# Reordering VectorE's work between experts, keeping the gated block in PSUM, and splitting the last gated block by 128 tokens

## The diff under test

`lower_tokens(i + 1)` moves from behind the loop over chunks to between the gating and the lowering of chunk 11. The gated product is written back into the bank of `b` instead of into `ga`, and both parts of `gs2` are made from there. For the last expert alone, chunk 11 is gated, rounded and lowered in three pieces of 128 tokens (all three gatings first, results in `ga`), with one count of each semaphore per piece, and the last two products are interleaved by token tile.

```diff
+        def gate_bank(c):
+            return ring[2 * (c % 2) + 1][:, 0:CAP]
...
+            def last_gates():
+                c, made_before = FFC - 1, E * FFC - 1
+                for t in range(CT):
+                    dve.tensor_tensor(ga[:, c % 2, t * P:t * P + P], ga[:, c % 2, t * P:t * P + P],
+                                      gate_bank(c)[:, t * P:t * P + P], ALU.mult).then_inc(g_ready, 1)
+                for t in range(CT):
+                    dve.wait_ge(gs_hi, made_before + t + 1)
+                    dve.tensor_tensor(gs2[:, c % 2, 1, t * P:t * P + P], ga[:, c % 2, t * P:t * P + P],
+                                      gs2[:, c % 2, 0, t * P:t * P + P].bitcast(F32), ALU.subtract).then_inc(gs_lo, 1)
...
-                    dve.tensor_tensor(ga[:, c % 2, :], ga[:, c % 2, :], ring[2 * (c % 2) + 1][:, 0:CAP],
-                                      ALU.mult).then_inc(g_ready, 1)
+                    if not more and c == FFC - 1:
+                        last_gates()
+                        break
+                    dve.tensor_tensor(gate_bank(c), ga[:, c % 2, :], gate_bank(c), ALU.mult).then_inc(g_ready, 1)
+                    if more and c == FFC - 1:
+                        lower_tokens(i + 1)
                     dve.wait_ge(gs_hi, i * FFC + (c + 1))
-                    dve.tensor_tensor(gs2[:, c % 2, 1, :], ga[:, c % 2, :], gs2[:, c % 2, 0, :].bitcast(F32),
+                    dve.tensor_tensor(gs2[:, c % 2, 1, :], gate_bank(c), gs2[:, c % 2, 0, :].bitcast(F32),
                                       ALU.subtract).then_inc(gs_lo, 1)
...
                 if more:
-                    lower_tokens(i + 1)
                     lower_hidden(i + 1, 0)
...
+                    if not more and c == FFC - 1:
+                        for t in range(CT):
+                            act.wait_ge(g_ready, i * FFC + c + (t + 1))
+                            act.activation(gs2[:, c % 2, 0, t * P:t * P + P], ga[:, c % 2, t * P:t * P + P], ACT.Copy
+                                           ).then_inc(gs_hi, 1)
+                        break
                     act.wait_ge(g_ready, i * FFC + (c + 1))
-                    act.activation(gs2[:, c % 2, 0, :], ga[:, c % 2, :], ACT.Copy).then_inc(gs_hi, 1)
+                    act.activation(gs2[:, c % 2, 0, :], gate_bank(c), ACT.Copy).then_inc(gs_hi, 1)
...
-                def last_product(c):
-                    pe.wait_ge(gs_lo, 1 + i * FFC + (c + 1))
-                    for t in range(CT):
+                def last_product(c, ts=range(CT)):
+                    for t in ts:
+                        pe.wait_ge(gs_lo, 1 + i * FFC + (c + 1) + (t if not more and c == FFC - 1 else 0))
...
-                    if c >= 1:
+                    if c >= 1 and (more or c < FFC - 1):
                         last_product(c - 1)
                         routing("last", c - 1)
                 if more:
                     first_up(i + 1)
-                last_product(FFC - 1)
+                    last_product(FFC - 1)
+                else:
+                    last_product(FFC - 2, (0, 1))
+                    last_product(FFC - 1, (0,))
+                    last_product(FFC - 2, (2,))
+                    last_product(FFC - 1, (1, 2))
```

## The program it belongs to

```python
def _moe_ref(x, w_gate, w1, w2):
    ...
    for e in range(E):                       # E = 8, 384 tokens each
        mask = assigned == e
        h = np.maximum(x[mask] @ w1[e], 0.0) # 384 -> 1024
        out[mask] = h @ w2[e]                # 1024 -> 384

def _moe2_ref(x, w_a, w_b, w_out):           # 384 -> 1536 -> 384
    a = x @ w_a
    b = x @ w_b
    return (a * b @ w_out).astype(np.float32)
```

## Baseline

| | |
|---|---|
| Median of three runs | 867.05 us |
| Profiled execution, its own time | 866.12 us |
| Its span in the profile | 864.1 us |
| TensorE matmul busy | 834.3 us (97%), 7261 matmuls |
| VectorE, GpSimd, ScalarE busy | 63%, 49%, 27% |
| Share of TensorE in the chain that ended last | 93% |
| Mean granted TensorE clock | 0.984 |
| Mean weight load of `last_product` (L1724) | 188 ns |
| Mean of VectorE's lower part of the gated block (L1211), SBUF operands | 752 ns, 96 times |
| Mean of VectorE's gating (L1208), one PSUM operand | 562 ns, 96 times |

### Profiler output for the unedited kernel

How to read it: one execution, slowest core, us unless ns; L and a number is a source line. 1 busy time by engine, 2 the same in 40 slices (tenths; PEclk the granted TensorE clock), 3 DMA queues, 4 the chain that set the end, 5 groups by cost and what they waited for, 6 DMA issues and landing times.

```text
span 864.1 us, 17942 instructions
## 1 busy us (share of the span) xinstructions
PE 834.3 (97%) x7261; PEld 802.5 (93%) x7261; DVE 542.0 (63%) x1289; ACT 234.9 (27%) x498; POOL 421.5 (49%) x445
## 2 busy tenths in 40 slices
PE   5999997699999999999999999999999999999997
PEld 4999996599999999999999999999999999999996
DVE  5767667787776767676767685768676522641221
ACT  1333331232331233123222322223222322331222
POOL 5687872540576047704770477047704670576001
PEclk9999998699999999999999999999999999999999
DMA  9898850320122012201210122012101210121000
GB/s 188 197 233 213 218 143 31 108 68 1 61 77 65 1 62 77 65 1 61 78 65 1 52 87 64 1 50 88 55 12 49 80 56 19 62 77 64 1 1 27
DMA packets 94017, 61.72 MB, mean 71 GB/s; under 512 B 79344, under 2 KB 83952, under 8 KB 93936
## 3 DMA queue, kind: packets, MB, share of 16 engines
q0 software_dynamic: 11008, 34.61, 12.9%
q1 hardware_dynamic: 78640, 21.25, 11.0%
q10 hardware_dynamic: 4288, 4.72, 1.5%
HBM read 51.13 MB, written 9.44 MB: 70 GB/s over the span
## 4 chain that ended last, share of the span: by engine, by line
PE 93%; DVE 3%; issue 1%; POOL 1%; ACT 1%; DMA 0%; DVEq 0%; POOLq 0%; ACTq 0%
PE bank L1650 42%; PE bank L1724 17%; PE bank L1693 12%; PE bank L1436 3%; PE bank L1458 3%; PE bank L1706 2%; PE bank L1447 2%; PE bank L1673 2%; PE bank L1416 2%; PE bank L1424 1%; PE bank L1485 1%; PE bank L1470 1%; PE bank L1710 1%; PE bank L1496 1%; PE bank L1556 1%
## 5 line engine op out<-in xcount | busy, mean ns | idle before, releaser
L1650 PE MATMUL bank<-act,w_all 128*128 128x384 f32 x1584 | 295.6, 337 | 0.0
L1650 PEld LDWEIGHTS bank<-act,w_all 128*128 128x128 f32 x1584 | 274.9, 188 | 0.0
L1724 PE MATMUL bank<-w_all,gs 128*128 128x384 f32 x864 | 167.6, 337 | 0.3 <-DVE gs L1211 0.3
L601 POOL DMA_INDIRECT wst<-in_moe_w,rows_i x47 | 50.7, 1079 | 235.8 <-DVE rows_i L1071 213.3
L1724 PEld LDWEIGHTS bank<-w_all,gs 128*128 128x128 f32 x864 | 150.1, 188 | 0.7 <-DVE gs L1211 0.6
L618 POOL TENSOR_TENSOR w<-wst,w 128x384 fp32r<-128x384 f32 (+1 forms) x100 | 126.2, 1262 | 40.2 <-ACT w L1361 34.8
L1693 PE MATMUL bank<-hs,w 128*128 128x384 f32 x576 | 112.8, 340 | 0.0
L1211 DVE TENSOR_TENSOR gs<-ga,gs 128x384 fp32r<-128x384 f32 x96 | 72.2, 752 | 56.8 <-ACT gs L1385 56.8
L1208 DVE TENSOR_TENSOR ga<-ga,bank 128x384 f32<-128x384 f32 x96 | 54.0, 562 | 82.7 <-PE bank L1650 77.4
L1385 ACT ACTIVATE gs<-ga 128x384 fp32r<-128x384 f32 x96 | 50.5, 526 | 192.6 <-DVE ga L1208 192.6
L1693 PEld LDWEIGHTS bank<-hs,w 128*128 128x128 f32 x576 | 100.4, 188 | 0.0
(11 more groups left out here) (254 smaller groups left out, 1055.6 us busy)
## 6 DMA issues: line engine op xcount, KB each, us to landing
kt<-in_k SPq DMA_DIRECT2D x24, 192.0 KB, 3.4
rt<-in_r SPq DMA_DIRECT2D x24, 192.0 KB, 4.1
vt<-in_v SPq DMA_DIRECT2D x24, 192.0 KB, 4.1
x_rows<-xs ACTq DMA_DIRECT2D x24, 192.0 KB, 2.9
raw<-in_moe_w_a SPq DMA_DIRECT2D x6, 384.0 KB, 4.1
raw<-in_moe_w_b SPq DMA_DIRECT2D x6, 384.0 KB, 5.0
raw<-in_moe_w_out SPq DMA_DIRECT2D x6, 384.0 KB, 4.1
wst<-in_moe_w,rows_i POOLq DMA_INDIRECT x106, 3.2
```

What stands on the lines that cost most here:

```text
L601: pool.indirect_dma_start(parts_of(m, k)[0], None, w1_rows, bass.IndirectOffsetOnAxis(ap=rows_i[:, k:k + 1], axis=0)).then_inc(landed(m, k ...
L1650: last = pe.matmul(dst, wt(a), mv(b), start=(n == 0 and (a, b) == (0, 0)), stop=(n == len(pairs) - 1 and (a, b) == (1, 0)))
L1724: last = pe.matmul(acc[t][:, 0:D], gs2[:, c % 2, a, t * P:t * P + P], wo2[:, b, c, :], start=(c == 0 and (a, b) == (0, 0)), stop=(c == FFC ...
```

## On the chip

The kernel needs nearly the same time, 0.45% less.

After the change the kernel takes 860.82 us (median of five runs, 860.52 to 863.1); the kernel before takes 866.88 us beside it (863.63 to 867.07). The ratio is 0.9955, with a 95% interval of 0.9939 to 0.9971. A second set on one chip gave 860.48 us against 865.92 us, ratio 0.9947 (0.9931 to 0.9962).

The account below looks back on a forecast made before the run. The prediction took TensorE, busy 97% of the span, as the bound. From 867.05 us it took 1.1 us between experts and 0.6 us at the end, giving 865.35, said as 865.5 us, range 864.5 to 866.7.

Parts of the forecast that it names:

- That TensorE can win only what it idles: Whole kernel: TensorE, busy 97% of the span, can gain only its idle time between experts and at the very end.
- The cost of the transitions: Between experts: three of seven waits for lowered tokens, 0.7 us in the view, cost about 1.1 us, which the change wins.
- lies off the path: Gated block's lowering: the PSUM operand brings the stretched 752 ns near the gating's 562 ns, off the path.
- The end of the last expert: Last expert's end: pieces of 128 tokens bring ScalarE's first copy and the three scatters about 0.6 us earlier.
- The way to slower: Chunk 11's lowering, behind the tokens, holds TensorE 0.4 us at seven transitions: about 868.2 us; slower by over 0.2%: 0.06.
- The base: Whole kernel before the change: 867.05 us, the time from which the forecast gains were subtracted.

## Afterwards

### Why the change gave twice the forecast gain

The forecast was 1.7 us less, from 867.05 to 865.35 us, said as 865.5. The median measured was 6.1 us lower (866.88 to 860.82 us). Of that the change itself gives about 3.45 us, which the traces show behind the first matmul of the first expert (693.7 to 690.3 us). The other 2.6 us fit the moment at which TensorE's clock rises, which was earlier in most runs of the kernel after. No changed instruction runs before it, so that part is luck as far as the runs show. Without it the gain would still have been twice the forecast: 867.05 less 3.45 is 863.6 us.

**The main cause.** Of the 3.45 us about 2.25 us are time that TensorE lost to VectorE operations held up by GpSimd, 0.5 us come with VectorE's new order in another way, and 0.7 us from the last gated block. VectorE's lower part of each gated block read and wrote only SBUF, and when GpSimd was at its arithmetic on the next expert's weights it was held: 752 ns in the mean and 2327 ns at most, for an operation of 557 ns. Between experts the lowering of the tokens stood behind it, and TensorE's first product of the next expert (`first_up`) stood behind the tokens. With GpSimd's arithmetic on those weights left out of the kernel before, the operation took 558 ns in the mean and 582 ns at most, no `first_up` was late, and the kernel was 2.0 us shorter behind the first of them. With one operand in PSUM it takes 557 ns and 560 ns at most while GpSimd works as ever. The Trainium skill says of this, in "SBUF — State Buffer", section "SBUF: two separate sides", that a VectorE operation with two inputs in SBUF and a GpSimd operation that reads SBUF exclude each other for a whole instruction. The trace before agrees in that only the 25 lowerings that overlap GpSimd's arithmetic are ever longer than 560 ns, and 15 of them end 0.42 us behind a subtraction of GpSimd; that the longest was held from 0.6 us ahead of that subtraction this doesn't explain.

**That TensorE can win only what it idles: right.** After the change TensorE waits for nothing of the experts' gating, and the distance between successive `first_up` starts is 86.55 to 86.56 us from the second expert to the seventh, where it was 86.68 to 87.35 us.

**The cost of the transitions, forecast as 1.1 us: this is the term that was mis-sized.** The waits view named three waits, 0.7 us in all, and the forecast scaled them by the one transition it had measured (0.44 us lost for 0.29 counted). The starts of the matmuls show five late ones, of 0.30 to 0.46 us, and at all seven transitions another 0.07 us between `first_up`'s first and second matmul, which are 0.25 us apart where after it is 0.18. That 0.07 us goes with the new order of VectorE's work alone (0.18) and stays with the bank alone (0.23 to 0.24) and with GpSimd's arithmetic left out (0.25); by what mechanism no run shows. Together that is 2.3 us (1.8 and 0.5). One of the two that the view doesn't name started at 343.06 us in the trace before, 1.98 us behind the product at 341.08 where 1.68 us is the pace; the idle time before it is 0.14 us, and before the other 0.13 us. The other term left out was the routing: the starts show another 0.45 us there at its one-hot products, which wait for a VectorE operation in SBUF that is held in the same way. 2.3 and 0.45 make 2.75 us, and the kernel with new order and bank, but with the last gated block whole, has 2.8 us less behind the first `first_up` (690.9 against 693.7 us).

**The bank "lies off the path": wrong.** With the gated block kept in PSUM and nothing else changed that stretch is 2.4 us shorter, with nothing but the tokens' lowering moved ahead 1.5 us. The lowering was on the path at the twelfth chunk of each expert, where the forecast itself had it ahead of the tokens. A stretched operation should have been counted at the place where something waits behind it, and not by its mean. With the new order alone the slow lowering still stood in front of the last product of its expert and once held its weight load for 0.30 us; the bank took that away too.

**The end of the last expert, forecast as 0.6 us: right.** With the last gated block in pieces and the last products interleaved, and nothing else changed, the stretch from the last `first_up` to the end was 0.7 us shorter (88.85 against 89.58 us). With the interleaving undone in the kernel after, 0.16 us of it was lost, in one trace. A piece took 0.23 us, where 0.25 to 0.3 us was estimated.

**The way to slower, 0.4 us at each of seven transitions: it didn't come.** After the change the lowering of chunk 11 ends 0.43 us ahead of its product, because it is no longer stretched and `first_up` covers it. With the new order alone, where it was still stretched, one transition of seven came 0.15 us late.

**The base.** The forecast took 867.05 us as the kernel's time, with a range of 2.2 us. But the kernel before ran from 863.6 to 868.0 us in one set of 29 runs, in two groups about 2 us apart. The early attention stretch starts at a lower pace (four equal matmuls in 1.12 us, and in 0.66 us once the granted clock is at its upper level), and the rise came anywhere from 16.9 to 23.0 us in nine traces; the late rises have the first `first_up` about 2 us later. The profiled execution before had the rise at 21.3 us and that after at 17.5 us, and so their spans differ by 5.2 us, 1.76 of them ahead of any changed instruction. A second trace of the unchanged kernel after, with the rise at 22.7 us, had a span of 861.1 us and 690.2 us behind the first `first_up`, as against 690.3 us. For runs without a trace the moment of the rise is inferred from the two groups. Filling TensorE's first waits made the rise come at 8.3 us, and the kernel after took 858.87 us.

What decides when the clock rises within those 6 us isn't settled; the runs show only that TensorE's own early work moves it. The Trainium skill says, in "TensorE: Matmul & The Clock Gate", section "What's actually happening", that the times at which the chip looks at TensorE's activity aren't tied to the kernel's start; the spread of the nine traces agrees, but doesn't prove it.

### What to carry to other kernels

Read what TensorE lost from the distances between starts of equal work and not from the waits view alone: it named three of five late starts and 0.7 of 2.3 us. Where VectorE and GpSimd both work in SBUF, look at the longest duration of an operation beside its median, and keep one operand in PSUM, or move out of the way what waits behind it. Before a difference of half a per cent is explained, split the span at the first changed instruction: what lies ahead of it is not the change's.

### What the runs showed of the hardware that was not expected

- The same VectorE operation on 128x384 values takes 546 to 560 ns in every execution with a PSUM operand, and 547 to 2327 ns without one; GpSimd's arithmetic stretches it, and its issue of indirect transfers alone did not (582 ns at most with the arithmetic left out). The hold stands inside VectorE's recorded duration, not in its idle time.
- With eleven early matmuls the granted clock rose at 7.6 us, and fell to 0.50 at 11.0 us behind a wait of TensorE of 2.1 us. It was back only at 21.3 us, so that the early rise was worth nothing in that run (862.2 us); with the wait filled too it stayed and was worth about 1.5 to 4 us (858.87 us, against 860.3 and 862.8 us for the two groups of the kernel after).
